# Hashed attention on one core: the next head's hash moved from behind the first score block to the front of the first value block

**Profile.** The page is one execution under the profiler, slowest core; times in us unless marked ns, Lnnn a source line. Parts: engine busy times, 40 slices in busy tenths (PEclk is TensorE's granted clock), DMA queues, the critical chain, the costliest instruction groups (busy, mean ns, idle before and its releaser), DMA issues. The chain is left out here.

```text
span 679.5 us, 11574 instructions
## 1 busy us (share of the span) xinstructions
PE 658.0 (97%) x3722; PEld 523.3 (77%) x3722; DVE 357.3 (53%) x823; ACT 383.1 (56%) x786; POOL 275.8 (41%) x225
## 2 busy tenths in 40 slices
PE   6999999999999999999999999999999999999987
PEld 4777767777767658888888888888888978788866
DVE  6778878788787753111141111411114768885582
ACT  5777777777777654333343333433335567676674
POOL 6535444453443025444564445654443013322120
PEclk9899999999999999999999999999999999999999
DMA  4223212231121892000000000000000000000102
GB/s 154 66 67 114 66 64 65 77 105 63 64 64 38 238 308 65 0 0 0 1 0 0 0 0 0 0 0 0 0 0 31 1 1 1 1 0 32 63 1 93
DMA packets 26922, 31.33 MB, mean 46 GB/s; under 512 B 9664, under 2 KB 20880, under 8 KB 26896
## 3 DMA queue, kind: packets, MB, share of 16 engines
q1 hardware_dynamic: 26896, 31.01, 14.6%
HBM read 26.75 MB, written 3.15 MB: 44 GB/s over the span
## 5 line engine op out<-in xcount | busy, mean ns | idle before, releaser
L889 DVE SCALAR_TENSOR_TENSOR hid_l<-psT,hid_h 128x512 fp32r<-128x512 f32 x48 | 33.2, 692 | 207.0 <-ACT hid_h L869 207.0
L425 ACT ACTIVATE probs<-psS,scale_bias 128x768 f32<-128x768 f32 x96 | 95.2, 991 | 32.2 <-DVE scale_bias L511 32.1
L920 POOL TENSOR_TENSOR w_l<-w_raw,w_h 128x512 fp32r<-128x512 f32 x48 | 61.7, 1285 | 95.6 <-ACT w_h L858 95.6
L501 DVE TENSOR_REDUCE negmax<-psS 128x1 f32<-128x768 f32 x96 | 91.6, 954 | 10.7 <-PE psS L331 9.1
L344 PEld LDWEIGHTS psT<-ident,probs 128*128 128x128 f32 x576 | 66.6, 142 | 23.1 <-issue 18.5
L344 PE MATMUL psT<-ident,probs 128*128 128x128 f32 x576 | 81.8, 278 | 2.1 <-ACT w_raw L434 1.2
L869 ACT ACTIVATE hid_h<-psT 128x512 fp32r<-128x512 f32 x48 | 28.8, 600 | 93.7 <-PE psT L819 93.7
L925 POOL TENSOR_TENSOR w_l<-w_raw,w_h 128x512 fp32r<-128x512 f32 x48 | 61.9, 1289 | 34.2 <-ACT w_h L862 34.2
L330 PE MATMUL psS<-k_hh,q_lh 128*128 128x384 f32 x192 | 72.8, 379 | 2.4 <-ACT probs L425 1.6
L819 PE MATMUL psT<-x_h,w_h 128*128 x192 | 74.8, 390 | 0.1
L819 PE MATMUL psT<-x_h,w_l 128*128 x192 | 74.7, 389 | 0.0
(11 more groups left out here) (188 smaller groups left out, 1428.2 us busy)
## 6 DMA issues: line engine op xcount, KB each, us to landing
raw<-qk SPq DMA_DIRECT2D x15, 768.0 KB, 4.7
w_raw<-w SPq DMA_DIRECT2D x16, 256.0 KB, 6.2
w_raw<-w SPq DMA_DIRECT2D x4, 1024.0 KB, 8.9
raw_v<-v_n SPq DMA_DIRECT2D x16, 192.0 KB, 2.4
out<-wqk_raw SPq DMA_DIRECT2D x11, 256.0 KB, 2.0
raw<-qk SPq DMA_DIRECT2D x2, 384.0 KB, 3.4
q_hb<-bits SPq DMA_DIRECT2D x30, 18.0 KB
k_lb<-bits SPq DMA_DIRECT2D x30, 18.0 KB
```

The lines of the kernel that those rows point to most:

```text
L425: nc.scalar.activation(probs[j % 3][:].rearrange("p (c n) -> p c n", c=2), psS[:, j % 2, :, 0:HALF], ACT.Exp, bias=scale_bias[:, p, j, 1:2 ...
L501: nc.vector.tensor_reduce(negmax[:, p, j:j + 1], psS[:, j % 2, :, 0:HALF], AXIS.XY, ALU.max, negate=True).then_inc(rowmax_ready, 1)
L889: nc.vector.scalar_tensor_tensor(out=hid_l[s][:], in0=psT[:, s, 0:TOK], scalar=0.0, in1=hid_h[s][:].bitcast(F32), op0=ALU.max, op1=ALU.sub ...
L920: nc.gpsimd.tensor_tensor(w1_l[s][:], w1_raw[:, f, :, :], w1_h[s][:].bitcast(F32), ALU.subtract).then_inc(w1_split, 1)
```

**Timings so far.**

- median of 3 runs: 679.6 us (679.35 to 680.25)
- the profiled execution's own time: 681.69 us
- span in the profile: 679.5 us
- PE, busy share of the span: 97%
- PEld (weight loads, overlap PE): 77%
- VectorE (DVE): 53%
- ScalarE (ACT): 56%
- GpSimd (POOL): 41%
- granted TensorE clock, mean: 0.997

**Reference program.**

```python
def _attn_ref(q, k, v, proj):
    scale = 1.0 / np.sqrt(D)
    q_bits = (np.einsum('bhsd,dk->bhsk', q, proj) > 0).astype(np.int64)
    k_bits = (np.einsum('bhsd,dk->bhsk', k, proj) > 0).astype(np.int64)
    powers = 2 ** np.arange(n_bits)                     # n_bits = 6
    mask = sum(q_bits * powers)[:, :, :, None] == sum(k_bits * powers)[:, :, None, :]
    scores = np.where(mask, scale * q @ k.T, -1e9)
    attn = np.exp(scores - max(scores))
    return (attn / (sum(attn) + 1e-9)) @ v

def reference(**kwargs):
    attn_out = _attn_ref(**attn_kwargs)
    x = attn_out.transpose(0, 2, 1, 3).reshape(B, S, H * D)
    return _moe2_ref(x=_moe_ref(x=x, **moe_kwargs), **moe2_kwargs)
```

**Modification.** On TensorE the hash of the next head moves from behind `transposes(h - 1, 4)` to the front of `value_products(h - 1, 0)`, behind the third score block. On VectorE the bits of the next head are made behind the third row maximum in place of in front of it. On ScalarE `round_q` moves behind `turn(h, 0)`, so that `round_q` and `copy_q` follow one another, and `turn(h, 1)` comes before the fourth exponential in place of after it. The matmuls, activations and DMAs themselves, their number and their sizes stay as they were.

```diff
                 def head(h, p):                     # TensorE
                     scores(h, p, 0)
                     transposes(h - 1, 1 - p, 4)
-                    hash_both(h + 1, 1 - p)
                     scores(h, p, 1)
                     transposes(h - 1, 1 - p, 5)
                     early_mix(h)
                     scores(h, p, 2)
+                    hash_both(h + 1, 1 - p)
                     value_products(h - 1, 1 - p, 0)
                     transposes(h, p, 0)
                     scores(h, p, 3)
...
                     exp(h, p, 1)                    # ScalarE
-                    round_q(h + 1, 1 - p)
                     exp(h, p, 2)
                     turn(h, p, 0)
+                    round_q(h + 1, 1 - p)
                     copy_q(h + 1, 1 - p)
+                    turn(h, p, 1)
                     exp(h, p, 3)
-                    turn(h, p, 1)
                     exp(h, p, 4)
                     copy_output(h - 1, 1 - p)
...
+                    row_factors(h, p, 2)            # VectorE
                     make_bits(h + 1, 1 - p)
-                    row_factors(h, p, 2)
                     turn(h, p, 0)
                     row_factors(h, p, 3)
                     row_factors(h, p, 4)
```

**Effect.** The kernel now needs 2.3% more time.

| | before | after |
|---|---|---|
| median | 679.48 us (5 runs beside it) | 695.76 us (695.32 to 696.14) |
| ratio, 95% interval | | 1.0229 [1.0218, 1.0240] |
| span in the profile | 679.5 us | 693.9 us |
| granted TensorE clock, mean | 0.997 | 0.997 |
| busy: PE, DVE | 658.0, 357.3 us | 662.1, 371.4 us |

The kernel became slower by 16.3 us. The forecast was 684.8 us, range 682.5 to 686.8. The clock is the same, and the number of instructions is the same (11574). VectorE, whose operations did not change in number or size, is busy for 14.1 us more. The spans of the two profiles are only 14.4 us apart because the profiled execution before was a long one: it took 681.69 us, 2.2 us above the median, where the one after took 696.13 us.

A forecast was written before the change was run, and what follows sets the result against it. TensorE was taken as the bound in the hashed-attention heads, almost never idle. Per head +0.70 - 0.33 = +0.37 us, over fourteen heads 5.2 us: 679.6 + 5.2 = 684.8 us, range 682.5 to 686.8.

The forecast's parts named there:

- The hash's new place: TensorE, each head: taking 0.80 us of hash from between score blocks saves 0.33; before the value block it costs 0.70.
- the way to a faster kernel: TensorE without the wait: hash's two tile-shape switches saved, 3.8 us in all, time 675.8 us; chance of faster 0.07.
- The sum of +0.37 us a head: TensorE, each steady head: +0.70 for the hash before the value block, -0.33 from the score-block stretch.
- the 5.2 us forecast: Whole kernel: +0.37 us per head over fourteen steady heads, with the first head counted as zero.
- ScalarE's and VectorE's new order costs nothing that I can see: ScalarE and VectorE, each head: third exponential sooner, fourth about unchanged, bits and queries with microseconds to spare; no cost.

**Why the prediction was wrong.**

The direction was right and the size was not: 695.8 us against a forecast of 684.8 us with a range of 682.5 to 686.8. Of the loss of 16.3 us, about 10.5 came from a collision of a VectorE add with a GpSimd operation, for which the forecast had nothing.

**The hash's new place: right, in mechanism and nearly in size.** The forecast was that taking the hash (0.80 us) out of the stretch from the first to the third score block gives back only 0.33 us of a head, because the third score block must wait for the first exponential to empty its PSUM slot, and that the hash in front of the value block costs 0.70 us in full. The trace after shows 3.75 us going to 3.44 us and a hash of 0.69 us. The wait is in the trace, about twice a head: in front of score blocks TensorE waited for an exponential 27 times, 8.5 us in all, in the stretch from 40 to 240 us, where it was 2 times and 0.6 us before. So the way to a faster kernel, which needed this wait to be absent, did not open. The sum of +0.37 us a head measured +0.33. With the other loss taken out in three ways (GpSimd's scaling started later, ScalarE's order put back, VectorE's copy put in front of the add), the kernel took 685.25, 684.87 and 685.23 us beside 680.39 us for the kernel before: +0.74%, +0.59% and +0.64%, that is 4.0 to 5.0 us for the 5.2 us forecast.

**The step that failed: "ScalarE's and VectorE's new order costs nothing that I can see".** The forecast put this at 0 us. I had looked at whether exponentials, bits and queries would be ready in time. The third exponential did come sooner (6.04 us behind the head's first scores, before 6.90) and the fourth about 0.5 us later. That cost nothing by itself: two kernels that kept this order without the late copy stood no higher than the hash's place explains (+0.74% and +0.64%, where 5.2 us are 0.77%). I had not looked at who works beside whom. The new order moves the rounding of the next queries on ScalarE behind the third exponential; GpSimd waits for that rounding (4.01 us of wait before, 6.30 after, in one head), so its split and its scaling slide later in the head. There the scaling (1.46 us) now starts 0.14 us ahead of VectorE's add on the row sums, a 128x6 operation of 0.16 us, which then ends 0.03 us behind the scaling: 1.35 us. The copy of the second transposed block stands behind the add, comes 1.2 us later, and TensorE, which has no slack, waits: third transposes to sixth score block 1.42 us, before 0.63.

**The main cause, with its number.** This collision is worth about 10.5 of the 16.3 us. The changed kernel stood at +2.29%; with nothing changed but a wait that starts GpSimd's scaling after the previous head's scores, the add fell back to 0.16 us and the kernel stood at +0.74% (685.25 us). The difference of 1.55% of 679.5 us is 10.5 us, to within about 2 us by the interval of the second ratio (1.0047 to 1.0102); the longer wait of 0.79 us, in each of the thirteen heads in which the add was held, makes 10.3 us. Exchanging the add and the copy on VectorE in the changed kernel, with the add still taking 0.95 us, gave the same time (685.23 us), so it is the lateness of the copy that TensorE pays for.

**Which part of the change brought it.** Not the hash: with the hash alone put back the kernel still took 690.31 us (+1.45%), with the add at 1.34 us. ScalarE's order is needed for it: with that alone put back the add was at 0.16 us and the time 684.87 us. But ScalarE's order alone is not enough: made by itself in the kernel before, it gave 681.09 us (+0.18%). There the bits, still in front of the third row maximum, delay the third exponential (6.90 us behind the head's first scores, 6.31 with the bits behind), so the add met only the last 0.34 us of GpSimd's split, took 0.37 us, and got in before the scaling. So it takes ScalarE's order together with the bits behind the third row maximum.

**What holds the add.** The traces show that the add ends 0.03 us behind the end of the GpSimd operation that it overlaps: at 156.72 for 156.69 in the changed kernel, at 152.60 for 152.57 with the hash put back, at 160.85 for 160.82 with ScalarE's order alone. The Trainium skill, page "SBUF — State Buffer", section "Who interferes with whom", says that VectorE in a two-port mode and GpSimd share a pair of ports, that the one which comes first has it for its whole instruction, and that the other is blocked and not slowed. By that rule the hold is the rest of the GpSimd operation, and the trace agrees: with 1.32, 0.93 and 0.34 us of it left, the add took 1.35, 0.95 and 0.37 us. Splitting the add into 128x5 and 128x1 left the loss as it was (696.6 us, the 128x5 part at 1.39 us), while VectorE's 128x1 scale and bias operations stayed at 0.15 to 0.21 us beside running GpSimd operations. The Trainium skill, page "VectorE: DVE Perf Modes", section "Mode 2×_2P — use both read ports for one tensor", asks for an outermost dimension that is even, or odd and equal in source and destination; the held 128x5 add, whose two sides are both five wide, agrees. That 128x1 operations are free of it is shown here only for the scale and bias operations.

**What I would have had to ask.** Both timelines before, VectorE's and GpSimd's, were at hand: the add stood 0.63 us behind the end of GpSimd's scaling (160.83 against 160.20). A change that moves GpSimd's work later by about 2 us while the add stays in its place had to bring them nearer. Whether they meet in a way that costs hangs on tenths of a microsecond: with 0.34 us of overlap the kernel was 0.18% slower, with 1.32 us the overlap cost 1.55%.

**What stays open.** About 1 us of the 16.3 is in neither account (10.5 by the comparison of ratios, 14 x 0.33 = 4.6 for the hash's place), less than the 2 us to which the first is known. The bits' new place was never run without either the hash's or ScalarE's. Whether another small operation in the add's place, one that reads PSUM for example, would go free of the hold was not tried.

**What to carry to other kernels.**

When a reorder moves the input of a GpSimd operation, lay its new span over VectorE's timeline, and look above all at tiny operations that read and write SBUF: one of 0.16 us can last as long as the GpSimd operation beside it. Put the operations that the bound engine waits for in front of such an operation, or start the GpSimd operation elsewhere in the period; either alone gave back the whole 10 us here. A group whose count and shapes are the same but whose mean duration has grown (161 to 1354 ns) is a collision to be looked for on another engine, since the profile books the hold as busy time and not as a wait.

**What the runs showed of the hardware that I had not expected.**

- A VectorE add of 128x6 or 128x5 from SBUF to SBUF that starts while a GpSimd operation from SBUF to SBUF runs ends about 0.03 us behind that operation: 1.35, 1.34, 0.95 and 0.37 us were measured, by how much of the GpSimd operation was left, where the add alone takes 0.16 us.
- GpSimd leaves 0.14 us between its split and its scaling (160.82 to 160.96), and a held add gets in there: it ended at 160.85.
- VectorE's scale and bias operations on 128x1 (0.15 and 0.20 us), and its copies from PSUM (0.55 us), kept their durations beside running GpSimd operations: all 96 bias operations of the changed kernel took 0.20 to 0.21 us, and a copy that began at 159.94, while GpSimd ran from 158.80 to 160.27, took 0.55 us.
- Hash and value products, both on tiles of 128x64, follow each other closely: from the start of the hash's four matmuls to the next start it is 0.69 us, where it was 0.80 us with operations of 128x128 tiles on both sides. The Trainium skill, page "TensorEngine Tiling (Array Packing)", section "Key Properties", says that changing the tiling mode drains TensorE; the 0.11 us agrees with that in direction.
